# Attention and experts in one kernel: which engine takes the low exponentials of steps 2 and 11, and the order of the transfer queue

### What is the reference?

```python
def _attn_ref(q, k, v, proj):
    B, H, S, D = q.shape                      # 2, 8, 768, 64
    scale = 1.0 / np.sqrt(D)
    q_bits = (np.einsum('bhsd,dk->bhsk', q, proj) > 0).astype(np.int64)
    k_bits = (np.einsum('bhsd,dk->bhsk', k, proj) > 0).astype(np.int64)
    powers = 2 ** np.arange(n_bits)           # 6 bits
    q_bucket = np.sum(q_bits * powers, axis=-1)
    k_bucket = np.sum(k_bits * powers, axis=-1)
    mask = q_bucket[:, :, :, None] == k_bucket[:, :, None, :]
    scores = scale * np.matmul(q, k.transpose(0, 1, 3, 2))
    scores = np.where(mask, scores, -1000000000.0)
    scores = scores - np.max(scores, axis=-1, keepdims=True)
    attn = np.exp(scores)
    attn = attn / (np.sum(attn, axis=-1, keepdims=True) + 1e-09)
    return np.matmul(attn, v)
```

### Which lines change?

In a steady pair VectorE now takes the low exponentials of steps 1, 3, 4 and 11 (1, 2, 3 and 4 before), and GpSimd those of 0, 2 and 5 to 10. On the transfer queue the sums are gathered earlier, the features of q and k go ahead of the shift row, the three high parts wait for the high rows alone, and the two stores of the inverses are one transfer.

```diff
-LOW_ON_DVE = (4, 5, 8, 9), (1, 2, 3, 4), (1, 3, 5, 7, 8, 9, 10, 11)
+LOW_ON_DVE = (4, 5, 8, 9), (1, 3, 4, 11), (1, 3, 5, 7, 8, 9, 10, 11)
...
-            def spread_parts(p, u, a):
-
-                sp.wait_ge(lo_ready, NX * p + NX)
-                parts_to(sp, u, a)
+            def spread_parts(p, u, a, which=range(5)):
+
+                if which[-1] < 3:
+                    sp.wait_ge(hi_ready, NX * p + NX)
+                else:
+                    sp.wait_ge(lo_ready, NX * p + NX)
+                parts_to(sp, u, a, which)
...
             def store_inverse(p):
                 sp.wait_ge(inverse_ready, p + 1)
-                for a in (0, 1):
-                    sp.dma_start(inverse_rows[a:a + 1, :].rearrange("o (p c) -> (o p) c", p=P), inverse[:, a, :]).then_inc(inverse_out, 16)
+                sp.dma_start(inverse_rows.rearrange("a (p c) -> p a c", p=P), inverse[:]).then_inc(inverse_out, 16)
...
                 spread_feature(p + 1, 1 - u, 0, "q")
-                lay_shift(p, u, 1)
+                if not first:
+                    gather_sums(p - 1)
+                sp.wait_ge(work_free, NI * p + at(p, "M", 1, KT - 1, 1) + 1)
                 spread_feature(p + 1, 1 - u, 1, "q")
                 for a in (0, 1):
                     spread_feature(p + 1, 1 - u, a, "k")
-                if not first:
-                    gather_sums(p - 1)
-                spread_parts(p + 1, 1 - u, 0)
+                lay_shift(p, u, 1)
+                spread_parts(p + 1, 1 - u, 0, range(3))
+                spread_parts(p + 1, 1 - u, 0, range(3, 5))
                 if not first:
                     store_inverse(p - 1)
```

More of the change, by code:

```diff
@@ L463, in store_inverse @@
                 sp.wait_ge(inverse_ready, p + 1)
-                for a in (0, 1):
-                    sp.dma_start(inverse_rows[a:a + 1, :].rearrange("o (p c) -> (o p) c", p=P), inverse[:, a, :]).then_inc(inverse_out, 16)
+                sp.dma_start(inverse_rows.rearrange("a (p c) -> p a c", p=P), inverse[:]).then_inc(inverse_out, 16)
             def spread_inverse(p):
-                sp.wait_ge(inverse_out, 32 * p + 32)
+                sp.wait_ge(inverse_out, 16 * p + 16)
                 for a in (0, 1):
@@ L1459, in invert @@
                 if not (isinstance(p, int) and p == 0):
-                    dve.wait_ge(inverse_out, 32 * p)
+                    dve.wait_ge(inverse_out, 16 * p)
                 dve.reciprocal(inverse[:], sums[:]).then_inc(inverse_ready, 1)
```

### Where does the old version spend its time?

How to read it: one execution, slowest core, us unless ns; L and a number is a source line. 1 busy time by engine, 2 the same in 40 slices (tenths; PEclk the granted TensorE clock), 3 DMA queues, 4 the chain that set the end, 5 groups by cost and what they waited for, 6 DMA issues and landing times.

```text
span 634.7 us, 10689 instructions
## 1 busy us (share of the span) xinstructions
PE 617.3 (97%) x3205; PEld 543.4 (86%) x3205; DVE 411.5 (65%) x733; ACT 393.8 (62%) x604; POOL 357.5 (56%) x271
## 2 busy tenths in 40 slices
PE   8899999999999999999999999999999999999996
PEld 6789989999999998888888888888878888898885
DVE  5787878787787855342336776327777457877682
ACT  3667777787878688544346664446656463767761
POOL 5837778796969675465555445554445814332321
PEclk9999999999999999999999999999999989999999
DMA  7676656565665723444455656574444657999810
GB/s 199 166 157 156 175 130 173 119 177 124 172 157 152 159 51 92 125 148 145 141 163 172 212 168 226 166 232 133 149 132 125 242 174 233 405 398 402 292 42 26
DMA packets 75291, 111.17 MB, mean 175 GB/s; under 512 B 12017, under 2 KB 38987, under 8 KB 75260
## 3 DMA queue, kind: packets, MB, share of 16 engines
q1 hardware_dynamic: 73138, 107.10, 56.6%
q0 software_dynamic: 1600, 3.10, 1.3%
q10 hardware_dynamic: 522, 0.59, 0.3%
HBM read 76.58 MB, written 13.45 MB: 142 GB/s over the span
## 4 chain that ended last, share of the span: by engine, by line
PE 55%; issue 22%; POOL 15%; DVE 3%; ACT 3%; DMA 1%; POOLq 1%; SPq 0%; ACTq 0%; DVEq 0%
PE value_ps L787 13%; POOL wo_lo L1866 7%; PE bank L1039 6%; PE work_ps L736 5%; PE bank L865 5%; POOL wi_lo L1862 5%; PE score_ps L762 4%; PE score_ps L769 4%; PE bank L1079 3%; PE bank L1050 3%; POOL probs_lo L1816 2%; PE bank L1025 1%; PE bank L875 1%; PE bank L877 1%; PE bank L876 1%
## 5 line engine op out<-in xcount | busy, mean ns | idle before, releaser
L1816 POOL TENSOR_TENSOR probs_lo<-probs,probs_hi 128x772 fp32r<-128x772 f32 x60 | 115.3, 1922 | 50.4 <-ACT probs L1164 50.2
L1424 DVE TENSOR_REDUCE half_max<-work_ps 128x1 f32<-128x384 f32 x180 | 97.7, 554 | 21.6 <-PE work_ps L736 16.8
L1157 ACT ACTIVATE probs_hi<-score_ps 128x768 fp32r<-128x768 f32 x96 | 78.2, 814 | 51.7 <-PE score_ps L769 51.3
L1866 POOL TENSOR_TENSOR wo_lo<-raw_rows,wo_hi 128x512 fp32r<-128x512 f32 x48 | 63.0, 1312 | 83.4 <-ACT wo_hi L1233 83.3
L1528 DVE TENSOR_TENSOR gf<-bank,sig 128x512 f32<-128x512 f32 x48 | 33.2, 691 | 96.9 <-ACT sig L1247 96.7
L1247 ACT ACTIVATE sig<-bank 128x512 f32<-128x512 f32 x48 | 28.7, 598 | 102.1 <-PE bank L865 102.0
L1862 POOL TENSOR_TENSOR wi_lo<-raw_rows,wi_hi 128x512 fp32r<-128x512 f32 x48 | 71.2, 1484 | 32.6 <-ACT wi_hi L1187 31.0
L787 PE MATMUL value_ps<-probs_hi,v_hi 128*128 128x386 f32 x192 | 66.5, 346 | 5.9 <-ACT den L1176 3.1
L736 PE MATMUL work_ps<-k_mask,q_mask 76*128 76x384 f32 x184 | 64.2, 352 | 1.8 <-DVE half_max L1424 1.6
L787 PE MATMUL value_ps<-probs_hi,v_lo 128*128 128x386 f32 x192 | 65.7, 342 | 0.0
L787 PE MATMUL value_ps<-probs_lo,v_hi 128*128 128x386 f32 x192 | 65.7, 342 | 0.0
(11 more groups left out here) (241 smaller groups left out, 1438.7 us busy)
## 6 DMA issues: line engine op xcount, KB each, us to landing
w_raw<-in_moe_w SPq DMA_DIRECT2D x8, 2048.0 KB, 12.9
raw_rows<-in_moe_w_in SPq DMA_DIRECT2D x48, 256.0 KB, 3.0
raw_rows<-in_moe_w_out SPq DMA_DIRECT2D x48, 256.0 KB, 2.7
w_raw<-in_moe_w SPq DMA_DIRECT2D x16, 512.0 KB, 4.0
w_more<-in_moe_w SPq DMA_DIRECT2D x4, 2048.0 KB, 13.7
q_hh<-hi_rows SPq DMA_DIRECT2D x32, 192.0 KB, 3.6
expert_rows<-pad_rows SPq DMA_DIRECT2D x19, 257.0 KB, 4.7
raw_q<-in_q SPq DMA_DIRECT2D x8, 384.0 KB, 3.3
```

The costliest lines, as they stand in the source:

```text
L1157: act.activation(probs_hi[s % RING][:, :, 0:HALF], score_ps[s % 2][:, :, 0:HALF], ACT.Exp, scale=float(D) ** -0.5)
L1424: dve.tensor_reduce(half_max[a][:, x, h:h + 1], ps, AX.X, ALU.max).then_inc(work_free, 1)
L1816: pool.tensor_tensor(probs_lo[s % RING][:], full[:], probs_hi[s % RING][:].bitcast(F32), ALU.subtract).then_inc(probs_pool, 1)
L1866: pool.tensor_tensor(wo_lo[:, s, :], raw_out[:, s, :], wo_hi[:, s, :].bitcast(F32), ALU.subtract).then_inc(wo_ready, 1)
```

### How fast was the old version?

| what | value |
|---|---|
| median of 3 runs | 636.14 us (635.03 to 636.69) |
| the profiled execution: own time | 636.66 us |
| the profiled execution: span | 634.7 us |
| busy: TensorE, VectorE, ScalarE, GpSimd | 617.3, 411.5, 393.8, 357.5 us |
| TensorE busy in the stretch 116 to 146 us (30 us) | 29.23 us |
| waits of TensorE's value matmuls for GpSimd's `probs_lo`, whole run | 2.3 us, 3 times |
| waits of TensorE's value matmuls for ScalarE's `den`, whole run | 3.1 us, 5 times |

### Did it help?

Change in run time: +1.2%.

| | median, us | ratio to the kernel before, 95% interval |
|---|---|---|
| kernel before, same runs | 635.65 (635.03 to 636.69) | |
| changed kernel | 643.51 (642.47 to 644.70) | 1.0125 (1.0109 to 1.0142) |

What follows compares the result with a forecast made beforehand. TensorE was taken to bound the steady pairs, so a delayed input costs time six times. The terms summed as 636.1 + 5 + 1 - 1.5 = 640.6 us; the prediction was 640.4 us, range 636.0 to 643.5.

Steps and rivals of the forecast that it cites:

- The late split of k: Steady pairs: GpSimd's step 2 low exponential delays k's split; TensorE waits 0.75 to 0.9 us, about 5 us in six pairs.
- GpSimd's relief: Head of a pair: GpSimd's late low parts go, 2.3 us of TensorE's waits; counted 1 us, as denominators end nearly as late.
- Step 11 on VectorE: Between two reductions of maxima: 0.96 us of work delays the matmul reusing a bank by 0.2 us, about 1 us in six pairs.
- The queue: Transfer queue: transfers land before their users in either order, so new order and single inverse store are worth nothing more.
- sums that leave earlier: Transfer queue: sums leaving earlier were counted as a gain of 0.5 us.
- The way to the other side: GpSimd's relief and earlier sums remove about 0.8 us in several pairs, k's split hides: about 633.5 us; chance of faster 0.13.

### Why was the prediction right in direction and too small?

The prediction said 640.4 us, 636.0 to 643.5 (its terms add up to 640.6); the changed kernel took 643.51 us against 635.65, which is 7.9 us more where 4.3 to 4.5 was forecast. The main cause of the 7.9 us is the one that the prediction named: in each of six steady pairs GpSimd's low exponential of step 2 stands ahead of its split of k, and TensorE waits for that split. With the split put first and nothing else altered the kernel took 634.78 us, where the kernel before took 634.90 in the same runs (ratio 0.9992, 0.9981 to 1.0004); a pair went from 30.40 to 28.98 us. With the engines' shares changed and the queue left as it was, the cost stayed: 645.17 us, ratio 1.0169 (1.0139 to 1.0199).

- **The late split of k: about 5 us forecast, 8.5 us measured. This is the term that was mis-sized.** The prediction took 0.75 to 0.9 us a pair, as the new end of the split's first half less the old start of its product. The path itself grew by that: from the start of ScalarE's first exponential of step 1 to the product it is 6.89 us before (111.88 to 118.77) and 7.71 after (115.39 to 123.10), 0.8 us more. But the old start was itself late, by a wait at the head of the pair that the same change shortens by 0.5 us. TensorE came to the product that much sooner, and waited that much longer. The matmul behind this wait follows 0.1 us later than usual, and with that it makes 1.4 us a pair.
- **What GpSimd's relief is worth: 1 us forecast in all, 0.5 us measured in each of five pairs, and none of it kept.** The prediction saw that the denominators (`den`) end nearly as late as GpSimd's low part, and took them for the bound. The first product of a pair with the values needs only their first half. GpSimd's low part was the bound there: in five pairs the product started 0.24 us after its end. TensorE's wait fell from 0.77 to 0.24 us, and the next wait took it back, since it is on a path through ScalarE and GpSimd that TensorE did not hold up: ScalarE begins step 2 3.24 us after step 1 in both traces. With the split put first the relief shows: a pair then lasts 28.98 us in place of 29.17.
- **What step 2 had held up on VectorE: not in the prediction.** In the first steady pair of the kernel before, VectorE's low part of step 2 stood ahead of q's masks and held a bank 0.2 us too long (the product of k started at 59.66, the mask that frees its bank ended at 59.53). That wait is gone after the change, and so is a later one of 0.2 us, whose cause was not looked into: 0.4 us, once. In the other pairs TensorE came to this product 0.5 us later, and nothing was to be seen of it. The wait came back in all six, 0.3 us each, when step 2 went back to VectorE and step 3 to GpSimd (637.16 us).
- **Step 11 on VectorE: about 1 us forecast.** Right in place and size: TensorE waits 0.2 us for the bank in each pair, 0.3 us with the later matmul behind it, 1.2 to 1.8 us in all. This is read from the traces of all six pairs; step 11 was not moved by itself.
- **The wait that the prediction did not have.** The lists of the first and the steady pairs no longer agree on how many low parts of GpSimd come up to step 10, and TensorE, which counts with the steady list, waits once for step 11: 1.5 us. By the traces 1.1 us of it came back when VectorE's four steps of the first pair were made 4, 5, 8 and 11 (642.34 us, ratio 1.0107, whose interval overlaps that of the changed kernel).
- **The queue: nothing forecast but 0.5 us for sums that leave earlier.** With the queue changed alone the kernel took 634.79 us, ratio 0.9995 (0.9976 to 1.0013). One steady pair of the kernel before was 29.69 us long, 0.5 more than its neighbours. In it the sums left 4.3 us after `den` began (83.72 to 88.01; 3.1 us a pair later), and VectorE waited 0.47 us for them. With the queue changed alone they leave after 0.9 us in the same pair, and no steady pair is longer than 29.2 us. That is consistent with the term, but too small to be seen in the time.
- **The way to the other side** (relief of GpSimd in several pairs, the late split hidden behind matmuls already queued) came half true: the relief came, the split did not hide, since the product stands in TensorE's program order and everything behind it waits.

The terms as read from the traces, in us: 8.5 for the split, 1.8 for step 11 and 1.5 where the first pair passes to the steady ones, less 2.6 for GpSimd's relief (five times 0.52), 0.5 for the sums, 0.4 for the two waits in the first steady pair and 0.2 at the head of the last pair (its wait for `den` fell from 0.62 to 0.39 us). They make 8.1, against 8.0 between the two spans.

### What carries over to other kernels?

When work moves to another engine, look at what stands behind it in that engine's order, and for how long the moved work blocks it: here the engine idled 1.7 us on an input while ready work stood behind. Work out a new wait from the path that feeds it, against the time at which the waiting engine would come if all that the same change relieves were relieved; a relief ahead of a new bound only lengthens the wait at that bound. Where a loop body counts semaphores by position in a list, check every list that is handed over to another.

### What did the runs show of the hardware?

- The same subtraction took 1919 ns on GpSimd (128x772) and 958 ns on VectorE before the change (128x768), a factor of 2.0. The Trainium skill, GPSIMD Engine Reference, section Engine selection, has GpSimd about two times slower for elementwise work with two inputs; the trace agrees. It was not the price that mattered here: with the same work on GpSimd and only the split of k put first the kernel took 634.78 us.
- A wait of TensorE costs more than its length. In the steady pairs the matmul after one lasts 0.44 to 0.45 us in the records where 0.34 is usual, and the next comes 0.28 to 0.29 us later where 0.18 is usual: 0.1 us for each wait. After the waits for GpSimd's low part at the head of a pair, before the change, it was a little less (0.41 us, and 0.25 to the next). What makes it was not tried.
- Where an instruction waits for two things, the trace may name the wrong one. In the kernel before, the wait at the head of five pairs was put down to `den` three times and to GpSimd's low part twice, at the same length (0.77 to 0.81 us). Its distance from either settles it: the product started 0.24 us after the end of GpSimd's part each time, and 1.07 to 1.09 us after the start of `den`, where 0.53 is enough in the changed kernel.
